# Where the operands of the dense layers' matrix products begin in SBUF: two fillings in a Fourier and dense-layer kernel

## The chip, the cores and the metric

The kernel runs on one core of one Trainium2 chip. The metric is the device time of one execution in microseconds (us), as the median of several runs. Lower is better.

## The reference

For each of 4 batches of 3,008 tokens with 256 features, the real part of a two-dimensional Fourier transform (over tokens and features), then two dense layers with a SiLU between them:

```python
X = np.fft.fft(x, axis=1)
X = np.fft.fft(X, axis=2)
x = X.real.astype(np.float32).reshape(B * S, D)   # 12032 x 256
h = x @ w_in                                      # 256 x 2048
g = h * (1.0 / (1.0 + np.exp(-h)))
return (g @ w_out).astype(np.float32)             # 2048 x 256
```

Everything is float32.

## The kernel before, in words

The transform over 3,008 tokens is split into lengths 47 and 64 (`N1`, `N2`). The length-47 part is done by TensorE with `dft47` as the stationary operand (`dft47_first` for the first batch, `dft47_part`, line 407, for the others), its result goes through DRAM (`a_scr`) and comes back as `a_in`, and the length-64 part (`dft64_tile`, line 441) has `a_in` as the stationary operand and `dft64` as the streamed one. The transform over features is folded into the weights of the first layer once, at the start (`transform_weights`, line 496), and symmetries leave about half of the tokens to be computed: 1,506 columns a batch, in three tiles (`TILES`) of 482, 512 and 512 columns.

The dense layers work in units: one unit is one tile and one of 16 blocks of 128 hidden features (`FB`), so there are 48 units a batch (`UNITS`) and 192 in all. float32 precision is kept by splitting each operand into a rounded part `_hi` (type fp32r) and a rest `_lo` and summing three products, `hi*hi`, `lo*hi` and `hi*lo`. A unit has 6 products of 128 x 128 by the tile's columns in layer 1 (`layer1`, line 457, through `split_product`, lines 452 to 455: stationary `e_hi`, `e_lo`, `o_hi`, `o_lo`, streamed `uv_hi`, `uv_lo`), and 12 in layer 2 (`layer2`, lines 469 to 494: stationary `wo_hi`, `wo_lo`, streamed `g_hi`, `g_lo`). Layer 2 of a unit runs three units (`LAG`) after its layer 1. A list of jobs written out by hand (`schedule`, line 63) sets the order on every engine: units, and between some of them the jobs of the 64-point transform of a later tile and of the 47-point transform of the next batch.

Beside TensorE, VectorE adds the middle row's contribution and forms `h` (`make_h`, line 699, which reads `e_mid` as one scalar a partition, line 707) and the rests of `uv` (line 692); ScalarE computes the SiLU twice, into `g` and rounded into `g_hi` (lines 607 and 609), and makes the rounded parts of the weights (`round_eo`, line 620, `round_wo`, line 624); GpSimd forms `g_lo` (line 359) and the sums of the next batch's input. SyncE issues all transfers. The stationary tensors of the dense layers are written in the first 60 us alone.

SBUF tensors are placed one after the other in the order in which they are declared in `build`, each at the next multiple of 32 bytes; those of the `early` stacks share their room with what is declared after them. A row of the declaration is a partition's length. The declarations that matter:

```python
dft47 = sb("dft47", [ROWS0, 6, ROWS1])                 # 2304 bytes a partition
dft64 = sb("dft64", [P, 2, P])                         # 1024
e_hi, e_lo = sb("e_hi", [P, FF], f32r), ...            # 8192 each, o_hi and o_lo too
wo_hi, wo_lo = sb("wo_hi", [P, FB, DIM], f32r), ...    # 16384 each
e_mid = sb("e_mid", [P, 2 * FB])[:, 0:FB]              # 128, of which 64 are used
xin = sb("xin", [ROWS0, XBUF, 4, 2, P])                # and all streamed tensors behind it
```

Of the kernel before, what the change touches and what calls it, by code (L numbers as in the profile page):

```python
# [26 lines left out]
P = 128  # L27
# [11 lines left out]
FB = FF // P  # L39
# [49 lines left out]
def build(nc, x, x_mid, w_in, w_out, dft47_t, mid47_t, dft64_t, fold_t, out):  # L89
# [8 lines left out]
    with ExitStack() as ctx:  # L98
        def sb(name, shape, dt=f32, stack=ctx):
            return stack.enter_context(nc.sbuf_tensor(name, shape, dt))  # L100
# [4 lines left out]

        dft47 = sb("dft47", [ROWS0, 6, ROWS1])
        dft64 = sb("dft64", [P, 2, P])
        e_hi, e_lo = sb("e_hi", [P, FF], f32r), sb("e_lo", [P, FF], f32r)
        o_hi, o_lo = sb("o_hi", [P, FF], f32r), sb("o_lo", [P, FF], f32r)
        wo_hi, wo_lo = sb("wo_hi", [P, FB, DIM], f32r), sb("wo_lo", [P, FB, DIM], f32r)  # L110

        e_mid = sb("e_mid", [P, 2 * FB])[:, 0:FB]

        xin = sb("xin", [ROWS0, XBUF, 4, 2, P])
        xs = sb("xs", [ROWS0, 2, 4, P])
# [759 lines left out]
```

## Time and profile before

| | |
|---|---|
| median of 3 runs | 881.12 us (880.99 to 881.31) |
| the profiled execution | 880.99 us |
| its span, first to last instruction | 879.2 us |
| TensorE busy | 866.0 us (99%) |
| VectorE, ScalarE busy | 435.5 us (50%) each |
| GpSimd busy | 558.9 us (64%) |
| DMA | 46.66 MB |

The profile gives instructions with their line, engine, start and length. PE is TensorE's matrix product, PEld its weight load (LDWEIGHTS), DVE VectorE, ACT ScalarE, POOL GpSimd. Ends of products are modelled and products are pipelined, so the length of a product says little and the distance between the starts of two is the measure of its pace. A plain float32 product stands as several records, an fp32r product as one.

### The profile page before, as it was taken

To read this page: it belongs to the slowest core of one execution; us is meant where nothing else is said; L and a number is where in the kernel's file an instruction comes from. 1 tells how busy PE (TensorE), PEld (TensorE's weight loads), DVE (VectorE), ACT (ScalarE), POOL (GpSimd) and SP (SyncE) were. 2 spreads that over 40 slices of the span, in tenths; PEclk is the share of its full clock that TensorE was granted. 3 is DMA by queue.
4 is the path that set the end of the run, shared out by engine and by line. 5 is a ranking of instruction groups with operands and counts; after the bars stand their busy time and mean duration, and the time that the engine had idled before them with its cause. 6 is when DMAs were issued, how large, how long until landed. Compare 5 with 4: busy or idle time off the path is not lost.

```text
span 879.2 us, 11289 instructions
## 1 busy us (share of the span) xinstructions
PE 866.0 (99%) x3912; PEld 703.5 (80%) x3912; DVE 435.5 (50%) x660; ACT 435.5 (50%) x474; POOL 558.9 (64%) x321
## 2 busy tenths in 40 slices
PE   6999999999999999999999999999999999999998
PEld 6578878778888887878888887877888888888886
DVE  5375444444554554445545544544545545445452
ACT  2474454454454455445455455455454455545443
POOL 1169878745657996955555897874556556555553
PEclk9999999999999999999999999999999999999999
DMA  9751130030015112012004212003000101000001
GB/s 261 218 144 47 37 93 1 14 106 25 1 52 128 37 30 81 1 40 81 25 0 137 60 37 89 5 0 120 25 1 33 52 0 46 1 1 22 27 1 48
DMA packets 27410, 46.66 MB, mean 53 GB/s; under 512 B 4900, under 2 KB 15880, under 8 KB 27364
## 3 DMA queue, kind: packets, MB, share of 16 engines
q1 hardware_dynamic: 27365, 46.01, 17.6%
q8 instruction: 34, 0.56, 0.3%
q14 instruction: 11, 0.09, 0.0%
HBM read 27.34 MB, written 18.66 MB: 52 GB/s over the span
## 4 chain that ended last, share of the span: by engine, by line
PE 95%; DVE 2%; DMA 2%; issue 1%; ACT 0%; SPq 0%; DVEq 0%; ACTq 0%
PE acc L486 20%; PE acc L484 20%; PE acc L490 20%; PE ring L453 10%; PE ring L454 10%; PE ring L455 10%; PE ring L415 2%; PE ring L448 2%; PE acc L504 1%; PE ring L430 1%; PE ring L431 1%; DMA u_mid<-mid_rows 1%; DMA dft<-dft_t 1%; DVE wo_lo L692 0%; DVE base L707 0%
## 5 line engine op out<-in xcount | busy, mean ns | idle before, releaser
L359 POOL TENSOR_TENSOR g_lo<-g,g_hi 128x1024 fp32r<-128x1024 f32 (+1 forms) x192 | 454.8, 2369 | 284.4 <-ACT g_hi L609 284.3
L607 ACT ACTIVATE g<-h 128x1024 f32<-128x1024 f32 (+1 forms) x192 | 200.4, 1044 | 396.5 <-DVE h L712 396.3
L707 DVE SCALAR_TENSOR_TENSOR base<-u_mid,e_mid,ring 128x512 f32<-128x512 f32 (+1 forms) x192 | 141.4, 736 | 334.0 <-PE ring L455 330.2
L484 PE MATMUL acc<-g_hi,wo_hi 128*128 128x512 f32 (+1 forms) x768 | 299.7, 390 | 0.0
L486 PE MATMUL acc<-g_hi,wo_lo 128*128 128x512 f32 (+1 forms) x768 | 299.7, 390 | 0.0
L490 PE MATMUL acc<-g_lo,wo_hi 128*128 128x512 f32 (+1 forms) x768 | 299.6, 390 | 0.0
L609 ACT ACTIVATE g_hi<-h 128x1024 fp32r<-128x1024 f32 (+1 forms) x192 | 197.1, 1027 | 0.0
L484 PEld LDWEIGHTS acc<-g_hi,wo_hi 128*128 128x128 f32 x768 | 144.5, 188 | 30.9
L486 PEld LDWEIGHTS acc<-g_hi,wo_lo 128*128 128x128 f32 x768 | 144.5, 188 | 30.9
L490 PEld LDWEIGHTS acc<-g_lo,wo_hi 128*128 128x128 f32 x768 | 144.5, 188 | 30.8
L711 DVE TENSOR_TENSOR h<-base,ring 128x512 f32<-128x512 f32 (+1 forms) x192 | 130.2, 678 | 19.4
L712 DVE TENSOR_TENSOR h<-base,ring 128x512 f32<-128x512 f32 (+1 forms) x192 | 128.7, 670 | 0.0
L453 PE MATMUL ring<-uv_hi,e_hi 128*128 128x512 f32 (+1 forms) x192 | 82.7, 431 | 1.7 <-DVE h L712 1.6
L454 PE MATMUL ring<-uv_hi,o_lo 128*128 128x512 f32 (+1 forms) x192 | 75.1, 391 | 0.0
L455 PE MATMUL ring<-uv_lo,e_hi 128*128 128x512 f32 (+1 forms) x192 | 75.0, 391 | 0.0
L455 PE MATMUL ring<-uv_lo,o_hi 128*128 128x512 f32 (+1 forms) x192 | 74.9, 390 | 0.0
L453 PE MATMUL ring<-uv_hi,o_hi 128*128 128x512 f32 (+1 forms) x192 | 74.8, 390 | 0.0
L454 PE MATMUL ring<-uv_hi,e_lo 128*128 128x512 f32 (+1 forms) x192 | 74.8, 389 | 0.0
L453 PEld LDWEIGHTS ring<-uv_hi,e_hi 128*128 128x128 f32 x192 | 36.2, 188 | 12.7 <-issue 3.9
L692 DVE TENSOR_TENSOR uv_lo<-ring,uv_hi 128x512 fp32r<-128x512 f32 (+1 forms) x24 | 16.3, 681 | 57.1 <-ACT uv_hi L598 57.1
L454 PEld LDWEIGHTS ring<-uv_hi,e_lo 128*128 128x128 f32 x192 | 36.2, 189 | 9.4 <-issue 3.4
L454 PEld LDWEIGHTS ring<-uv_hi,o_lo 128*128 128x128 f32 x192 | 36.1, 188 | 7.8
(50 smaller groups left out, 469.9 us busy)
## 6 DMA issues: line engine op xcount, KB each, us to landing
xin<-x_dev SPq DMA_DIRECT2D x28, 384.0 KB, 5.2
out_t<-out_sb SPq DMA_DIRECT2D x32, 256.0 KB, 2.3
a_in<-a_scr SPq DMA_DIRECT2D x48, 128.0 KB, 2.3
a_scr<-a_out SPq DMA_DIRECT2D x12, 384.0 KB, 3.2
out_t<-out_sb SPq DMA_DIRECT2D x16, 241.0 KB, 3.4
win<-w_in SPq DMA_DIRECT2D x4, 512.0 KB, 7.5
wout<-w_out SPq DMA_DIRECT2D x2, 1024.0 KB, 8.1
u_mid<-mid_rows SPq DMA_DIRECT2D x8, 256.0 KB, 4.0
```

The lines of the kernel that those rows point to most:

```text
L359: nc.gpsimd.tensor_tensor(g_lo[r % LAG][:, :, 0:WIDTH[j]], g[:, r % 2, :, 0:WIDTH[j]], g_hi[r % LAG][:, :, 0:WIDTH[j]].bitcast(f32), ALU.s ...
L453: nc.tensor.matmul(dst, w_hi, v_hi, start=start, stop=False)
L454: nc.tensor.matmul(dst, w_lo, v_hi, start=False, stop=False)
L455: return nc.tensor.matmul(dst, w_hi, v_lo, start=False, stop=stop)
L484: nc.tensor.matmul(acc[:, a, 0:WIDTH[j]], wo_hi[:, f, w], g_hi[r % LAG][:, s, 0:WIDTH[j]], start=f == 0, stop=False)
L486: nc.tensor.matmul(acc[:, a, 0:WIDTH[j]], wo_lo[:, f, w], g_hi[r % LAG][:, s, 0:WIDTH[j]], start=False, stop=False)
L490: last = nc.tensor.matmul(acc[:, a, 0:WIDTH[j]], wo_hi[:, f, w], g_lo[r % LAG][:, s, 0:WIDTH[j]], start=False, stop=f == FB - 1)
L607: nc.scalar.activation(g[:, r % 2, :, 0:WIDTH[j]], h[:, r % 2, :, 0:WIDTH[j]], ACT.Silu)
L609: nc.scalar.activation(g_hi[r % LAG][:, :, 0:WIDTH[j]], h[:, r % 2, :, 0:WIDTH[j]], ACT.Silu).then_inc(g_hi_ready, 1)
L707: nc.vector.scalar_tensor_tensor(base[:, r % 2, w], u_mid[j][:, :], e_mid[:, f:f + 1], ring[:, half, 0, w], ALU.mult, ALU.add).then_inc(ba ...
L711: nc.vector.tensor_tensor(h[:, r % 2, 0, w], base[:, r % 2, w], ring[:, half, 1, w], ALU.add)
L712: nc.vector.tensor_tensor(h[:, r % 2, 1, w], base[:, r % 2, w], ring[:, half, 1, w], ALU.subtract).then_inc(freed[half], 1)
```

## The change

It adds a tensor of 128 bytes a partition that nothing uses, ahead of the stationary tensors, and makes the row of `e_mid` 512 bytes instead of 128. No instruction is added or removed.

```diff
         dft47 = sb("dft47", [ROWS0, 6, ROWS1])
         dft64 = sb("dft64", [P, 2, P])
+
+        sb("fill", [P, 32])
         e_hi, e_lo = sb("e_hi", [P, FF], f32r), sb("e_lo", [P, FF], f32r)
         o_hi, o_lo = sb("o_hi", [P, FF], f32r), sb("o_lo", [P, FF], f32r)
         wo_hi, wo_lo = sb("wo_hi", [P, FB, DIM], f32r), sb("wo_lo", [P, FB, DIM], f32r)
-
-        e_mid = sb("e_mid", [P, 2 * FB])[:, 0:FB]
+        e_mid = sb("e_mid", [P, 8 * FB])[:, 0:FB]
```

## Rows read from the trace of the kernel before

**Rows 1.** The page: span, TensorE's busy time and share, its granted clock
```profile
span 879.2 us, 11289 instructions
...
PE 866.0 (99%) x3912; PEld 703.5 (80%) x3912; DVE 435.5 (50%) x660; ACT 435.5 (50%) x474; POOL 558.9 (64%) x321
...
PEclk9999999999999999999999999999999999999999
```

**Rows 2.** The page: the chain that ended last, by engine and by line
```profile
PE 95%; DVE 2%; DMA 2%; issue 1%; ACT 0%; SPq 0%; DVEq 0%; ACTq 0%
PE acc L486 20%; PE acc L484 20%; PE acc L490 20%; PE ring L453 10%; PE ring L454 10%; PE ring L455 10%; PE ring L415 2%; PE ring L448 2%; PE acc L504 1%; PE ring L430 1%; PE ring L431 1%; DMA u_mid<-mid_rows 1%; DMA dft<-dft_t 1%; DVE wo_lo L692 0%; DVE base L707 0%
```

**Rows 3.** Windows, 300 to 400 us: length, then busy us of each engine
```profile
300.00:400.00 100.00, 100.00 (x432) 79.31 (x431) 47.26 (x72) 51.18 (x54) 75.83 (x52) 1.00 0.13 41
```

**Rows 4.** Groups: busy us, mean ns of one, idle before and its releaser
```profile
L484 PE MATMUL acc<-g_hi,wo_hi 128*128 128x512 f32 (+1 forms) x768 | 299.7, 390 | 0.0
L486 PE MATMUL acc<-g_hi,wo_lo 128*128 128x512 f32 (+1 forms) x768 | 299.7, 390 | 0.0
L490 PE MATMUL acc<-g_lo,wo_hi 128*128 128x512 f32 (+1 forms) x768 | 299.6, 390 | 0.0
...
L453 PE MATMUL ring<-uv_hi,e_hi 128*128 128x512 f32 (+1 forms) x192 | 82.7, 431 | 1.7 <-DVE h L712 1.6
```

**Rows 5.** Timeline of PE, nine 482-column units: start us, length us
```profile
67.53 0.39 PE L453 MATMUL ring<-uv_hi,e_hi 128*128 128x482 f32 x1
...
103.17 0.40 PE L453 MATMUL ring<-uv_hi,e_hi 128*128 128x512 f32 x1
```

**Rows 6.** Timeline of PE, four 512-column units: start us, length us
```profile
182.51 0.39 PE L453 MATMUL ring<-uv_hi,e_hi 128*128 128x512 f32 x1
...
199.23 0.40 PE L453 MATMUL ring<-uv_hi,e_hi 128*128 128x512 f32 x1
```

**Rows 7.** Groups: the weight loads of layer 2 and of the 64-point transform
```profile
L484 PEld LDWEIGHTS acc<-g_hi,wo_hi 128*128 128x128 f32 x768 | 144.5, 188 | 30.9
...
L448 PEld LDWEIGHTS ring<-dft,a_in 128*128 128x128 f32 x192 | 24.9, 191 | 2.9 <-DVE h L712 0.7 <-issue 0.5
```

**Rows 8.** Timeline of PE and PEld ahead of two 64-point transforms
```profile
205.97 0.40 PE L490 MATMUL acc<-g_lo,wo_hi 128*128 128x512 f32 x1
...
207.37 0.39 PE L490 MATMUL acc<-g_lo,wo_hi 128*128 128x512 f32 x1
207.37 1.08 PEld L448 LDWEIGHTS ring<-dft,a_in 128*128 128x128 f32 x8
207.59 1.05 PE L448 MATMUL ring<-dft,a_in 128*128 128x98 f32 x8
...
211.04 0.39 PE L490 MATMUL acc<-g_lo,wo_hi 128*128 128x512 f32 x1
...
212.67 0.49 PE L448 MATMUL ring<-dft,a_in 128*128 128x98 f32 x3
```

**Rows 9.** Timeline of PE ahead of a 47-point transform
```profile
119.57 0.40 PE L490 MATMUL acc<-g_lo,wo_hi 128*128 128x512 f32 x1
...
121.19 1.88 PE L415 MATMUL ring<-xc,dft 120*96 120x512 f32 x4
```

**Rows 10.** The chain in order of time: twelve records of the weights' folding
```profile
22.50 5.15 PE acc L504 x12
```

**Rows 11.** Groups of VectorE and ScalarE that write or read moved tensors
```profile
L692 DVE TENSOR_TENSOR uv_lo<-ring,uv_hi 128x512 fp32r<-128x512 f32 x16 | 11.1, 692 | 41.0 <-ACT uv_hi L598 41.0
...
L692 DVE TENSOR_TENSOR o_lo<-acc,o_hi 128x512 fp32r<-128x512 f32 x4 | 2.8, 692 | 8.7 <-ACT o_hi L622 8.7
...
L622 ACT ACTIVATE e_hi<-acc 128x512 fp32r<-128x512 f32 x4 | 2.4, 592 | 4.1 <-PE acc L504 4.1
L622 ACT ACTIVATE o_hi<-acc 128x512 fp32r<-128x512 f32 x4 | 2.3, 570 | 0.0
...
L707 DVE SCALAR_TENSOR_TENSOR base<-u_mid,e_mid,ring 128x512 f32<-128x512 f32 (+1 forms) x192 | 141.4, 736 | 334.0 <-PE ring L455 330.2
```

## The prediction, made before the change was timed

> **What bounds the kernel now.** I read the page's head first: TensorE is busy for 866.0 of 879.2 us, 99%, and its granted clock is at full speed in all forty slices, so the level is 2.4 GHz throughout [rows 1]. The chain that ended last says the same in another way: 95% of it is PE, and the products of the dense layers (lines 484, 486, 490 and 453 to 455) are nine tenths of it [rows 2]. The stretch from 300 to 400 us has PE busy for all of its 100 us beside 51 us of ACT, 47 of DVE and 76 of POOL [rows 3], so no other engine is near to setting the pace. The groups of the page give the count: 3 x 768 products of layer 2 and 6 x 192 of layer 1, 3,456 in all, and almost no idle time before them (1.7 us before one group, none before the others) [rows 4].
>
> A busy PE is not yet a PE at its peak, so the next question is the pace. I take it from starts in the timeline, since the ends are modelled. A unit is 18 products (6 of layer 1, 12 of layer 2). Nine units with 482 columns run from 67.53 to 103.17 us: 35.64 / 162 = 0.2200 us each [rows 5]. Four with 512 columns run from 182.51 to 199.23: 16.72 / 72 = 0.2322 us [rows 6]. At 2.4 GHz the columns alone would take 200.8 and 213.3 ns, so each product carries **19 ns** that do not depend on its width (19.2 and 18.9). Two thirds of the products are 512 wide: 2,304 x 0.2322 + 1,152 x 0.2200 = 535.0 + 253.4 = **788.4 us**, the only place in which this change can gain or lose much.
>
> **The change part by part.** *What it moves.* It adds and removes no instruction, wait or transfer. The built program of before places dft47 at byte 16,512 of each partition; 2,304 bytes of dft47 and 1,024 of dft64 follow, so e_hi begins at 19,840, which is 384 past a multiple of 512. The other stationary tensors (e_lo, o_hi, o_lo, wo_hi, wo_lo) are whole multiples of 512 long and have the same 384. They end at 85,376, and 128 bytes of e_mid bring xin and everything behind it (uv_hi, uv_lo, g_hi, g_lo) to a multiple of 512 already. Slices start at steps of 512 bytes (stationary) and of 2,048 bytes (streamed). So the first filling, 128 bytes, moves the stationary operands from 384 to 0; the second, 384 bytes in e_mid's row, only hands the streamed ones on from one multiple of 512 to the next. Of the title's two halves one is true before: what changes is the stationary residue alone, and e_mid's.
>
> *The 3,456 products.* Cost of a stationary operand at residue 0 in place of 384 is what no row shows directly; three rows bound it.
> First, the load's own length: 188 ns for the dense layers at 384, 191 ns for L448, whose stationary a_in begins at byte 134,656, an exact multiple of 512 [rows 7]. An aligned load is no shorter.
> Second, where the load lies: LDWEIGHTS for a product starts with the product before it and is over after 188 of 232 ns [rows 7, 8], so 44 ns of slack cover it. A shorter load gives nothing; if that cover were gone, each ns would cost 3.5 us.
> Third, the nearest experiment that the trace holds: before each part of the 64-point transform the last L490 streams 512 columns of g_lo (residue 0) while the aligned a_in is loaded under it (both start at 207.37) [rows 8]. If the 19 ns came from loading at a bad residue, this one product would be short of them. The seven products from 205.97 to 207.59 take 1.62 us, those from 211.04 to 212.67 take 1.63, and seven at the steady pace take 7 x 0.2322 = 1.625. The product with the aligned load is no faster, to within 5 ns. With dft47 under it (its slices begin 128, 0, 384 or 256 bytes past a multiple of 512) the seven from 119.57 to 121.19 take 1.62 [rows 9]. Three kinds of residue, one pace.
> So the unknown lies between -5 and +5 ns each, -17.3 to +17.3 us, by these rows; the far end on the gaining side is that all of the excess is spoiled alignment: L504, plain fp32 with 512 columns, takes 5.15 / 12 = 0.429 us for twice 213.3, which leaves 2.5 ns a record and 1.25 a pass [rows 10]. 19.05 - 1.25 = 17.8 ns x 3,456 = 61.5 us. I take **0**, by the row that is nearest, the aligned load under an fp32r stream.
>
> The Trainium skill speaks against this change: "SBUF — State Buffer", "Who interferes with whom", gives TensorE one read port for the moving operand and another, independent one for LDWEIGHTS, and says that PE never waits on anyone. By that rule a stationary operand's place cannot touch the stream, and the sum is unchanged; the seven-product rows agree, the unexplained 19 ns leave it open.
>
> *Writes into the moved tensors.* They occur in the first 60 us alone: eight copies and eight subtractions for e and o, four and four for wo. The same subtraction with 512 columns takes 692 ns into uv_lo (residue 0) and 692 into o_lo (residue 384), and ScalarE's copies into e_hi and o_hi, both at 384, differ by 22 ns among themselves [rows 11]. 0, at most 24 x 0.02 = 0.5 us either way. e_mid is read as one scalar per partition by L707, which sits idle for 334 us of the run waiting for PE [rows 11]; 0.
> *Everything behind e_mid* keeps its residue: 0.
>
> The sum is 0. The profiled execution took 880.99 us, a span of 879.2 and 1.8 around it; the median of the three runs is 881.12, 0.13 above. Forecast: **881.0 us**.
>
> **The rivals.** *A, no effect:* above, 881.0, own range 880.2 to 881.8 (spread of the runs and the 0.5 us of the first stage).
> *B, faster: the 19 ns are a collision of load and stream.* Both start within 10 ns of one another, each reads its own run of addresses, and the two sit 384 bytes apart modulo 512; a common beginning could let them go without meeting. For it: the 19 ns exist, do not depend on width (a load's length does not either), and almost vanish in plain fp32, where the load lies under twice as long a stream. Against it: the aligned a_in load, and that the pace is the same for every stationary slice. Full price: 880.99 - 61.5 = 819.5 us; a part of it, 2 ns each, gives 874.1.
> The Trainium skill, "TensorE: Matmul & The Clock Gate", "Back-to-back issue gap", puts an isolated warm gap at N / 2.4 + 2.5 ns, 215.8 for 512 columns; an estimate by that page is a gain of 57 us, 824 us, if the residue is what keeps this kernel from it.
> *C, slower: load and stream now start on the same residue at the same moment.* If reads on one residue hinder each other, the aligned layout makes them meet at the start of every product. Its place is the start of each of the 3,456 products; its price, from the only aligned 128-column loads of a transform here, is their 3 ns (191 against 188), passed on to the stream: 3,456 x 3 = 10.4 us, 891.4 us. It decides from 0.51 ns a product (1.76 us / 3,456). For it: the 3 ns. Against it: in L448 loads follow one another at short distance, which alone can lengthen them, and the seven products ahead of them show nothing.
> *D, the change doesn't do what it says:* if the layout were rounded up to larger units, nothing would move at all; this gives A's time and is counted there.
>
> **How the numbers follow.** A with D 0.73, B 0.15, C 0.12. 0.2%, 1.8 us, is about what a measurement of this kernel can tell from no change. The likeliest case gives 881.0. Its own range holds nearly 0.73; reaching up to 891.4 takes in most of C, and down to 874.1 B's small effects, together a little over 0.8. B's full price stays outside. Faster 0.15, same 0.73, slower 0.12.
>
> **What the profile after would show.** If right: a 482-column unit of 3.96 us and a 512-column unit of 4.18 as now, LDWEIGHTS at 188 ns, PE at 866 us, the same idle times. If B: units of 3.64 and 3.86 us, PE still at 99%, everything behind the first stage moved forward. If C: units longer by 18 x 3 ns = 0.05 us, and LDWEIGHTS at 191. A changed time with unchanged units would put the cause in the first 60 us or in the transforms, which I cost at nothing. I am wrong if the steady pace of the products moves by more than half a nanosecond.

## The result and the profile after

The changed kernel takes 868.28 us (median of 4 runs, 867.62 to 868.39) against 881.06 us of the kernel before beside it (880.77 to 881.31): a ratio of 0.9854, 95% interval 0.9836 to 0.9871. It is faster by 1.5%, 12.8 us. The forecast was 881.0 us and no change, with a range from 874.1 to 891.4: the time lies 5.8 us under its lower end.

The page of the kernel after has the same number of instructions and the same full clock; TensorE is busy for 854.3 us in place of 866.0, and the other engines' busy times are as they were [rows 1].

```profile
span 866.6 us, 11289 instructions
...
PE 854.3 (99%) x3912; PEld 704.7 (81%) x3912; DVE 435.1 (50%) x660; ACT 435.4 (50%) x474; POOL 558.4 (64%) x321
...
PEclk9999999999999999999999999999999999999999
...
L485 PE MATMUL acc<-g_hi,wo_hi 128*128 128x512 f32 (+1 forms) x768 | 297.1, 387 | 0.0
...
L485 PEld LDWEIGHTS acc<-g_hi,wo_hi 128*128 128x128 f32 x768 | 144.7, 188 | 27.7
...
L454 PE MATMUL ring<-uv_hi,e_hi 128*128 128x512 f32 (+1 forms) x192 | 82.2, 428 | 1.0 <-DVE h L713 0.8
```

(Lines 484 and 453 of before are 485 and 454 here.) The weight load's own length has not moved, 188 ns as in [rows 7], and the idle time before the products is 1.0 us in place of 1.7 [rows 4]. So the load's length gave none of the time, and the waits gave under 1 us: TensorE's busy time fell by 11.7 of the 12.6 us by which the span fell. The pace of the products gave the rest. These are the starts of the first and the last of nine 482-column units and of four 512-column units, from the timeline of TensorE after, the same units as in [rows 5, 6]:

```profile
67.61 0.38 PE L454 MATMUL ring<-uv_hi,e_hi 128*128 128x482 f32 x1
...
103.25 0.40 PE L454 MATMUL ring<-uv_hi,e_hi 128*128 128x512 f32 x1
...
181.14 0.39 PE L454 MATMUL ring<-uv_hi,e_hi 128*128 128x512 f32 x1
...
197.46 0.39 PE L454 MATMUL ring<-uv_hi,e_hi 128*128 128x512 f32 x1
```

Nine units: 35.64 / 162 = 0.2200 us, the mean pace of before. Four units: 16.32 / 72 = 0.2267 us in place of 0.2322. The loss of 5.5 ns stands in the 512-column products alone: 2,304 x 5.5 = **12.7 us** of the 12.6 by which the span fell (879.2 to 866.6). The 482-column products gained nothing.

### The profile page after: what moved, and what is told of

Its sections match the earlier page's. It is cut to its first block, busy times and chain, and to the rows that moved or that the text cites. A ratio compares the mean times of both kernels' runs of the same rounds, so it can differ in the third digit from the quotient of the medians.

```text
span 866.6 us, 11289 instructions
## 1 busy us (share of the span) xinstructions
PE 854.3 (99%) x3912; PEld 704.7 (81%) x3912; DVE 435.1 (50%) x660; ACT 435.4 (50%) x474; POOL 558.4 (64%) x321
## 4 chain that ended last, share of the span: by engine, by line
PE 96%; DVE 2%; issue 1%; DMA 0%; ACT 0%; DVEq 0%; ACTq 0%
PE acc L485 20%; PE acc L491 20%; PE acc L487 20%; PE ring L454 10%; PE ring L456 10%; PE ring L455 10%; PE ring L416 2%; PE ring L449 2%; PE acc L505 1%; PE ring L431 1%; PE ring L432 1%; DMA xin<-x_dev 0%; PE ring L531 0%; DVE wo_lo L693 0%; DVE base L708 0%
## 5 line engine op out<-in xcount | busy, mean ns | idle before, releaser
L491 PE MATMUL acc<-g_lo,wo_hi 128*128 128x512 f32 (+1 forms) x768 | 297.2, 387 | 0.0
L491 PEld LDWEIGHTS acc<-g_lo,wo_hi 128*128 128x128 f32 x768 | 144.5, 188 | 28.3
L456 PEld LDWEIGHTS ring<-uv_lo,e_hi 128*128 128x128 f32 x192 | 36.1, 188 | 7.2
```

The lines of the kernel that those rows point to most:

```text
L456: return nc.tensor.matmul(dst, w_hi, v_lo, start=False, stop=stop)
L491: last = nc.tensor.matmul(acc[:, a, 0:WIDTH[j]], wo_hi[:, f, w], g_lo[r % LAG][:, s, 0:WIDTH[j]], start=False, stop=f == FB - 1)
```

## The experiments

"Distance" below is the start of the stationary slice less that of the stream, modulo 512 bytes: 384 before, 0 after. A residue is what is left of a start address after division by 512. The theories at the start: **S**, the residue of the stationary operand counts by itself; **R**, the distance of the two counts; **J**, both have to be whole multiples of 512; **M**, it is e_mid's longer row or its place. The diffs of runs 1, 3, 5 and 6 and of the probes are against the changed kernel, that of run 2 against the kernel before.

**1. The first filling alone** (stationary operands at 0, streamed ones at 128).

```diff
-        e_mid = sb("e_mid", [P, 8 * FB])[:, 0:FB]
+        e_mid = sb("e_mid", [P, 2 * FB])[:, 0:FB]
```

> The first filling alone: stationary operands begin at residue 0 modulo 512, xin and all streamed operands 128 bytes past a multiple. S (only the stationary residue counts): the whole gain stays, 868 us, 512-column products 0.2267 us apart. R (load and stream must have the same residue): no gain or little, 881 us, 0.232. J (both have to be at a multiple of 512): 881 us or slower than before. M (it is e_mid's longer row, or its place): 881 us, and the pace of the products as before.

Measured: 880.72 us, ratio to the kernel before 1.0003 (0.9993 to 1.0013). Four 512-column units, in the timeline of this kernel:

```profile
182.12 0.40 PE L454 MATMUL ring<-uv_hi,e_hi 128*128 128x512 f32 x1
...
198.85 0.39 PE L454 MATMUL ring<-uv_hi,e_hi 128*128 128x512 f32 x1
```

16.73 / 72 = 0.2324 us: the pace of before, with the stationary operands just where the changed kernel has them. S falls.

**2. The second filling alone** (both at 384).

```diff
-        sb("fill", [P, 32])
```

> The second filling alone: stationary operands stay at residue 384, streamed ones go from 0 to 384 as well. S: no gain, 881 us, 0.232 us a 512-column product. R: the whole gain, 868 us, 0.2267. J: 881 us or slower. M: 868 us with the pace of the products unchanged.

Measured: 868.26 us, ratio 0.9857 (0.984 to 0.9873), the whole gain with not one stationary operand moved. In its timeline:

```profile
180.85 0.39 PE L453 MATMUL ring<-uv_hi,e_hi 128*128 128x512 f32 x1
...
197.17 0.39 PE L453 MATMUL ring<-uv_hi,e_hi 128*128 128x512 f32 x1
```

16.32 / 72 = 0.2267. J falls too, since nothing here is at a multiple of 512. M foresaw this time too, but with the pace of the products unchanged, and the pace did change. The length of e_mid's row does not order the times either: 384 bytes (run 3 below) gain nothing, 256 bytes (run 5) gain all. **R holds**: what counts is where load and stream stand to one another.

**3. Distance 128** (first filling 256 bytes, e_mid's row 384).

```diff
-        sb("fill", [P, 32])
+        sb("fill", [P, 64])
-        e_mid = sb("e_mid", [P, 8 * FB])[:, 0:FB]
+        e_mid = sb("e_mid", [P, 6 * FB])[:, 0:FB]
```

> First filling twice as long, second shorter by as much: stationary residue 128, streamed operands at 0. S and J, if only a full multiple of 512 helps: 881 us, 0.232 us. If the pace depends on how far the load is from the stream (R as a matter of degree): some other pace than 0.232 and 0.2267, the time 881 minus 2304 times the difference.

Measured: 880.42 us, ratio 0.9996 (0.9987 to 1.0006). Four 512-column units take from 182.08 to 198.80 us in its timeline, 0.2322 us a product. Distance 128 is as bad as 384.

**4. Probes of the distance.** Behind the changed kernel's last product, 18 series of 42 products, each on a line of its own. Nothing of the computation is left out; the time of 1,037.84 us is the kernel's and the probes'.

```diff
+            mm = nc.tensor.matmul
+            gs = g_hi[0].rearrange("p s n -> p (s n)")
+            dst = ring[:, 0, 0, :]
+            n = range(42)
+            for i in n: mm(dst[0:128, 0:512], e_hi[:, i % 14 * P + 0:i % 14 * P + 128], gs[:, 0:512], start=True, stop=True)
...
```

> The changed kernel, whole, with 18 times 42 fp32r products behind its end that read parts of e_hi and of g_hi and whose results nobody reads, each series on a line of its own; no other engine works then. Stationary residues 0, 32, 64, 128, 192, 256, 320, 384, 448 under 512 columns at residue 0; 0 and 384 under 482 and 496 columns; streams at 128 and 384; 64 stationary columns; one stationary slice again and again. S: 0.2267 us for every series with stationary residue 0, 0.232 for 384, whatever the stream; R: 0.2267 where both residues agree, 0.232 where they differ. Under 482 columns 0.220 at both residues, as in the two kernels. If what a load costs the stream grows with its bytes, 64 stationary columns give half the excess over 0.2133 (0.220), else all of it. If the residue acts through the step from one slice to the next, the same slice again and again gives another pace than 0.232.

The chain of this kernel in order of time (start us, length us, line, products) gives each series' total:

```profile
862.62 9.53 PE ring L586 x42
872.15 9.79 PE ring L587 x42
891.73 9.77 PE ring L589 x42
911.29 9.54 PE ring L591 x42
930.63 9.77 PE ring L593 x42
950.20 9.23 PE ring L595 x42
959.43 9.23 PE ring L596 x42
978.42 9.75 PE ring L598 x42
988.17 9.53 PE ring L599 x42
997.70 9.25 PE ring L600 x42
1006.95 9.37 PE ring L601 x42
1016.32 9.66 PE ring L602 x42
```

L586, distance 0: 9.53 / 42 = 0.2269 us. L587, distance 32: 0.2331, and L588, L590, L592 and L594 (64, 192, 320 and 448) are within 0.01 us of it. L589 and L593, distances 128 and 384: 0.2326. L591, distance 256: 0.2271, as good as 0. L598, the stream moved by 384 under a stationary slice at 0: 0.2321. L599, both at 384: 0.2269. So the period is 256 bytes and the distance alone tells good loads (0.2267 us a product) from bad ones (0.2323 to 0.2333), with no other engine at work. One slice loaded again and again at distance 384 (L603) takes 9.80 in all, 0.2333 us, so the step from one slice to the next is not what makes 384 bad. Under 482 columns the mean is the same (L595 and L596, 9.23 at distances 0 and 384), as in the two kernels; under 496 columns it is 9.25 against 9.37 (L600, L601). The forecast that a load of 64 columns would take half the excess was wrong: L602 is slower, 0.2300, than the full load at the same distance. An excess in proportion to the loaded bytes is out.

**5. Distance 256 in the kernel** (first filling 384 bytes, e_mid's row 256).

```diff
-        sb("fill", [P, 32])
+        sb("fill", [P, 96])
-        e_mid = sb("e_mid", [P, 8 * FB])[:, 0:FB]
+        e_mid = sb("e_mid", [P, 4 * FB])[:, 0:FB]
```

> First filling 384 bytes, second 128: stationary operands at residue 256 modulo 512, streamed ones at 0. R256 (what counts is the distance of the two modulo 256, as the second and third series of the probes hint): the whole gain, 868 us, 512-column products 0.2267 us. R512 (modulo 512): 881 us, 0.232 us.

Measured: 867.90 us, ratio 0.986 (0.9843 to 0.9876). Four 512-column units take from 180.16 to 196.47 us, 0.2265 us a product. The period is 256 bytes, not 512, in the kernel too.

**6. The first filling ahead of dft47**, so that the 64-point transform has its stationary and its streamed operand at a multiple of 256 from one another too.

```diff
+        sb("fill", [P, 32])
         dft47 = sb("dft47", [ROWS0, 6, ROWS1])
         dft64 = sb("dft64", [P, 2, P])
-
-        sb("fill", [P, 32])
```

> The changed kernel with its first filling ahead of dft47 instead of behind dft64, so that dft64, streamed over a_in in the 64-point transform, is a multiple of 256 bytes away from it as well (128 before). If only fp32r products are bound by their loads: 868 us as the changed kernel, the 192 records of that transform 0.111 us apart as now. If plain fp32 products with short streams feel it too: up to 4.7 ns a record less, 192 x 4.7 = 0.9 us, 867.4.

Measured: 868.55 us, ratio 0.9865 (0.9848 to 0.9881). One transform in the chain of this kernel, then the same one in the chain of the changed kernel:

```profile
127.02 0.89 PE ring L449 x8
```

```profile
127.05 0.89 PE ring L449 x8
```

0.89 / 8 = 0.111 us a record in both. The plain fp32 products of this transform, 128 columns wide, take no notice of the distance. Why is not shown: their loads of 191 ns are longer than the 111 ns between their starts, so it is not that each load lies under a longer stream.

**7. Probes of the pattern, the width and the type.** 22 series of 42 again; 1,058.61 us in all.

```diff
+            for i in n: mm(dst[0:128, 0:512], e_hi[:, i % 14 * P + (96 if i % 2 else 0):i % 14 * P + (96 if i % 2 else 0) + 128], gs[:, 0:512], start=True, stop=True)
+            for i in n: mm(dst[0:128, 0:512], e_hi[:, i % 14 * P + (0 if i % 7 == 6 else 96):i % 14 * P + (0 if i % 7 == 6 else 96) + 128], gs[:, 0:512], start=True, stop=True)
+            for i in n: mm(dst[0:128, 0:512], e_hi[:, i % 14 * P + (96 if i % 7 == 6 else 0):i % 14 * P + (96 if i % 7 == 6 else 0) + 128], gs[:, 0:512], start=True, stop=True)
...
```

> The changed kernel, whole, with 22 times 42 products behind its end that nobody reads. Series with loads at distance 0 (A) and 384 (B) mixed under 512 columns: A and B in turn; one A in seven; one B in seven. Own (each product pays for its own load alone, 226.7 or 232.4 ns): 229.5, 231.5 and 227.5 ns on average. Rhythm (a product's start depends on those before it, so that a lone A among Bs gains nothing): one A in seven stays at 232.4, and A and B in turn lies nearer to 232 than to 227. Widths 480, 466, 464, 448, 384, 256 at distance 0 and 480, 448, 256 at 384: if a stream is read in pieces of 16 columns, distance 0 gives (the width rounded up to 16, plus 32) / 2.4: 213.3, 213.3, 206.7, 200.0, 173.3, 120.0 ns; at 384 more, but no more than 7 ns. The same aligned slice again and again: 226.7 if the step between slices is nothing. 32 and 96 stationary columns at distance 0, 64 at 384: no value forecast, the first probe had 229.9 for 64 at 0; if fewer bytes loaded cost less, under 226.7. Distances 16, 96 and 240 bytes: 233.3 like the other odd ones. bf16 products of 512 columns at distances 0, 64 and 128 bytes: if the excess comes from fp32r's four bytes a column, 213.3 plus at most 3 ns at each.

Its chain in order of time:

```profile
862.16 9.81 PE ring L586 x42
871.97 9.75 PE ring L587 x42
881.71 9.60 PE ring L588 x42
891.31 9.10 PE ring L589 x42
900.41 8.68 PE ring L590 x42
909.09 8.82 PE ring L591 x42
926.42 7.30 PE ring L593 x42
933.73 5.03 PE ring L594 x42
1019.75 9.60 PE ring L604 x42
1038.43 1.73 PE ring L608 x8
1047.49 3.45 PE ring L609 x16
```

The first three are the ones that matter for the prediction. Good and bad distances in turn (L586): 9.81 / 42 = 0.2336 us, **slower than bad ones alone** (9.77). Had each product paid for its own load alone, it would be 9.65 in all. One good one in seven (L587) takes 9.75; the totals carry some 0.01 us from the series ahead, so I take the last 28 distances between starts, from the timelines of this kernel and of run 4 (there L593, all at 384):

```profile
874.81 0.40 PE L587 MATMUL ring<-g_hi,e_hi 128*128 128x512 f32 x1
...
881.32 0.39 PE L587 MATMUL ring<-g_hi,e_hi 128*128 128x512 f32 x1
```

```profile
933.50 0.39 PE L593 MATMUL ring<-g_hi,e_hi 128*128 128x512 f32 x1
...
940.00 0.40 PE L593 MATMUL ring<-g_hi,e_hi 128*128 128x512 f32 x1
```

6.51 us here and 6.50 there: four good loads of 28 gained nothing, where paying one by one would have saved 0.023 us. One bad load in seven (L588): 9.60, 0.2286, so that a single bad load costs its seven (9.60 - 9.53) / 6 = 12 ns, twice the 5.7 a product that it costs where all are bad. In these mixed series the step from one slice to the next changes as well, but a step of nothing at distance 0 (L598) takes 9.55, against 9.53 with the usual one.

Products do not pay one by one: the pace belongs to a **rhythm** of several. Read to the nanosecond, the traces show it in the kernels too. Before, the distances between 512-column starts repeat, within 1 ns, a sequence of 14: 228, 230, 233, 240, 233, 231, 231, 229, 230, 232, 241, 232, 231, 232. The probe at distance 384 (run 4, L593) falls into the same sequence. After, nearly all are 226 or 227. At 482 columns the distances are 216 and 224 in turn before, and 218, 220, 222 in turn after: another rhythm with the same mean.

Widths at distance 0 took 0.2167 (480 columns, L589), 0.2067 (466, L590), 0.2100 (464, L591), 0.1738 (384, L593) and 0.1198 us (256, L594). 466 columns are quicker than 464, and only 384 and 256 are where rounding up to 16 columns puts them: the idea of pieces of 16 falls. Distance 384 cost 0.14 us a series at 480 columns (9.24 in all), 0.05 at 448 (8.56 against 8.51) and nothing at 256 (4.98). Loads of 32 and 96 columns at distance 0 took 9.73 and 9.66, both more than full ones; loads of 64 columns took 9.64 at distance 384, no more than the 9.66 of run 4 at distance 0, so with them the distance makes no difference. Distances of 16 and 96 bytes (9.81 and 9.84) are bad, and 240 bytes (L604, 9.60) lies between good and bad. bf16 products of 512 columns at distances 64 and 128 take 1.73 / 8 and 3.45 / 16, both 0.216 us: 2.7 ns over the columns' 213.3, where fp32r products of that width have 13.4 at best. The Trainium skill, "TensorE: Matmul & The Clock Gate", "Back-to-back issue gap", puts the isolated gap of warm products at N / 2.4 + 2.5 ns, and the bf16 series agree with it; for fp32r the measurement differs, and it decides.

**8. Probes of widths near 482** and of the stream's start under 482 columns.

```diff
+            for i in n: mm(dst[0:128, 0:484], e_hi[:, i % 14 * P + 0:i % 14 * P + 0 + 128], gs[:, 0:484], start=True, stop=True)
...
+            for i in n: mm(dst[0:128, 0:482], e_hi[:, i % 14 * P + 0:i % 14 * P + 0 + 128], gs[:, 28:510], start=True, stop=True)
...
```

> The changed kernel, whole, with 23 times 42 fp32r products behind its end that nobody reads: widths 484, 486, 488, 490, 492, 494, 498, 500, 502, 504, 508 and 510 at distance 0; then 482 columns with the stream 8, 16, 32, 48, 64, 80, 96 and 112 bytes further on, and 484 with it 32, 64 and 96 further on. So far 466 columns took 206.7 ns (30 cycles of 2.4 GHz over its width), 496 and 512 took 32 over, 464 and 480 40, 482 46. If the excess follows from the width alone and a few columns more can be cheaper than 482 (a rhythm that locks at some widths): one of 484 to 494 is under 220.0 ns, down to 215. If 482 is slow for where its loads fall: one of the shifted starts is under 220.0. If neither, 482 columns can't be had under 220.0 by either way.

Some series of its chain: 484, 486 and 488 columns, then 482 columns with the stream 16, 32 and 112 bytes further on, then 484 columns with it 32 bytes further on:

```profile
862.66 9.18 PE ring L586 x42
871.85 9.23 PE ring L587 x42
881.08 9.48 PE ring L588 x42
984.55 9.14 PE ring L599 x42
993.70 9.24 PE ring L600 x42
1039.81 9.16 PE ring L605 x42
1048.97 9.10 PE ring L606 x42
```

That is 0.2186, 0.2198 and 0.2257 us for two columns more each time; 0.2176, 0.2200 and 0.2181 for 482 columns begun elsewhere, and 0.2167 for 484. So the distance can matter at 482 columns as well, at other places than at 512: both forecasts of a cheaper neighbour were met, by 1 to 3 ns.

**9 and 10. The first tile's stream further on**, by 112 and by 16 bytes (the second has a 4 in place of 28).

```diff
+SHIFT = [28, 0, 0]
+STREAM = [slice(SHIFT[j], SHIFT[j] + WIDTH[j]) for j in range(TILES)]
...
-            uv_hi.append([sb(f"uv_hi{j}{s}", [P, 512], f32r)[:, 0:WIDTH[j]] for s in range(2)])
+            uv_hi.append([sb(f"uv_hi{j}{s}", [P, 512], f32r)[:, STREAM[j]] for s in range(2)])
...
```

(and the same in place of `0:WIDTH[j]` for uv_lo, g_hi and g_lo)

> The changed kernel with the first tile's 482 streamed columns (uv_hi, uv_lo, g_hi, g_lo) begun 112 bytes further on in their buffers; the other tiles as in the changed kernel. By the probe the 1,152 products of that width go from 220.0 to 217.75 ns, 2.6 us: 865.7 us, units of 482 columns in 3.92 us instead of 3.96. If in the kernel, where the stationary operand changes its tensor from product to product, the rhythm is another than in the probe: 3.96 us and 868.3 us, or slower.

> The same with 16 bytes instead of 112. By the probe 218.0 ns in place of 220.0, 2.3 us: 866.0 us, units of 482 columns in 3.924 us. Otherwise 3.96 us and 868.3 us, or slower.

Measured: 863.61 us for 112 bytes, ratio 0.9808 (0.9795 to 0.9822), and 866.17 for 16 bytes, ratio 0.9833 (0.982 to 0.9846). The second is what the probe promised; the first is 2.1 us better than forecast, and its timeline of TensorE shows why. The starts of the first of nine 482-column units and of the unit behind them, in the first batch and then for the same nine units in the second batch:

```profile
67.28 0.38 PE L456 MATMUL ring<-uv_hi,e_hi 128*128 128x482 f32 x1
...
102.56 0.40 PE L456 MATMUL ring<-uv_hi,e_hi 128*128 128x512 f32 x1
...
272.97 0.38 PE L456 MATMUL ring<-uv_hi,e_hi 128*128 128x482 f32 x1
...
307.53 0.39 PE L456 MATMUL ring<-uv_hi,e_hi 128*128 128x512 f32 x1
```

35.28 / 162 = 0.2178 us, as in the probe. 34.56 / 162 = 0.2133 us, the columns plus 12.5 ns. It is the same loop body with the same addresses, widths and order, in two rhythms: distances of 224, 212 and 217 ns in turn in the first batch, 213 and 214 ns in the second and in the two behind it. With 16 bytes every batch stays at 0.2178 us. What decides which rhythm is entered was not tried.

## Why the prediction was wrong

*What bounds the kernel.* Right, and the gain lies where the prediction said that alone much could be gained or lost: in the 3,456 products' pace.

*What the change moves.* Right as to the addresses, and half wrong in what was made of it: "what changes is the stationary residue alone". Runs 1 and 2 show that neither residue counts by itself; the distance went from 384 to 0.

*The 3,456 products* is the step that failed, at "I take **0**, by the row that is nearest". The seven products ahead of a transform [rows 8] hold one aligned load among six at distance 384. Run 7 built that pattern, and its 28 products with four good loads take what 28 without any take. The row could not have shown the gain, because the pace is one of a run of products. The "Three kinds of residue, one pace" [rows 8, 9] were all of them single loads in a bad series.

The row was far from the case in another way, which run 7 does not test: its aligned load belongs to a plain fp32 product. In the trace after, where the series is good, the load of dft47 under the last L491 lies at distance 128, and that of a_in at distance 0. Seven products ahead of each:

```profile
119.48 0.39 PE L491 MATMUL acc<-g_lo,wo_hi 128*128 128x512 f32 x1
...
121.07 1.88 PE L416 MATMUL ring<-xc,dft 120*96 120x512 f32 x4
...
130.29 0.39 PE L491 MATMUL acc<-g_lo,wo_hi 128*128 128x512 f32 x1
...
131.88 0.38 PE L449 MATMUL ring<-dft,a_in 128*128 128x128 f32 x2
```

Both take 1.59 us, the steady 7 x 0.2267, and to the nanosecond the last of the seven takes 227 to 229 ns in either place. A single plain fp32 load shows no difference here, good or bad. Whether the rhythm or the type of the load hid the effect before the change is not separated.

A second slip stood beside it: by the prediction's own words those rows left everything from -5 to +5 ns a product open, 17.3 us either way, and the range was cut at 2 ns, 6.9 us. The loss was 5.5 ns on two thirds of the products, 12.7 us. Nor did the rows resolve 5 ns in one product, since steady distances themselves run from 228 to 241 ns.

*Slack.* Time is left between a load's end and the next start after, too (39 ns, 188 of 227), and it says nothing of the gain: the load's end is not what sets the pace.

*The rule of the two ports.* The Trainium skill, "SBUF — State Buffer", "Who interferes with whom", has two independent read ports and a TensorE that never waits on anyone. The prediction took from it that a stationary operand's place cannot touch the stream. With no other engine at work, products of the same stationary slices take 0.2269 or 0.2321 us by the distance of the stream alone (run 4, L586 and L598). Here the measurement differs, and decides.

*The rivals.* B named the place and the kind, the distance of the two reads, and was given 0.15. That they collide, as B says, is not shown; that their distance counts is. Its size was off: of 19 ns, 5.5 went, and in two thirds of the products; 12.7 us in place of 61.5 or of 6.9. What B called the excess of a spoiled alignment is mostly there at distance 0 too (13.4 ns). C fell: 188 ns a load, as before. A fell with the step above.

*The terms put at nothing elsewhere* hold: the 482-column pace is 0.2200 before and after, the 64-point transform's records are 0.111 us, and the 512-column products' 12.7 us are all of the span's 12.6, to within some tenths.

What causes the dependence inside TensorE stays open. Shown are its period of 256 bytes, that it is the distance, that the plain fp32 products of the 64-point transform and bf16 products do not have it at the distances tried, that the time does not fall with fewer columns loaded, and that products lock into rhythms. That load and stream meet in the same part of the memory is a picture that fits a period of addresses; no run here shows the memory's parts.

## What to carry to other kernels

In a chain of fp32r products bound by TensorE, place stationary and streamed tensors a multiple of 256 bytes from one another, then measure the distance between starts at each width that is used, since the best start differs by width (112 bytes further on was worth another 4.7 us at 482 columns, by the two medians). A pace that is the same in every record is not thereby the floor: compare it with columns / 2.4 GHz. And a lone odd case in a trace does not price a change that makes all cases odd, when the pace is set by a run of neighbours.

## What was not expected of the hardware

The pace is not smooth in the width: 466 columns 0.2067 us, 464 columns 0.2100, 480 columns 0.2167, 482 to 492 columns mostly 0.2200. Alternating good and bad distances is slower than bad ones alone (0.2336 against 0.2326). And one loop body ran at two steady paces in one execution, 0.2178 us in the first batch and 0.2133 in the three others.
